# Attention values loaded for two head pairs at a time, blocks dealt to row halves in order

**Trace summary.** The page is one execution under the profiler, slowest core; times in us unless marked ns, Lnnn a source line. Parts: engine busy times, 40 slices in busy tenths (PEclk is TensorE's granted clock), DMA queues, the critical chain, the costliest instruction groups (busy, mean ns, idle before and its releaser), DMA issues.

```text
span 865.1 us, 16899 instructions
## 1 busy us (share of the span) xinstructions
PE 839.7 (97%) x6196; PEld 718.0 (83%) x6196; DVE 540.2 (62%) x785; ACT 501.6 (58%) x895; POOL 203.0 (23%) x280
## 2 busy tenths in 40 slices
PE   7888989999999999999999999999999999999998
PEld 4667767788888888888888989998998998999997
DVE  7878867999999999999986543233223223223222
ACT  4778767888898889888975442222223222223222
POOL 8667864921110041520010002002002002001000
PEclk9999999999999999999999999999999999999999
DMA  8677887278577567431010002002002001000000
GB/s 233 195 210 221 264 242 278 77 259 293 195 260 255 185 174 242 113 88 51 25 53 10 1 2 74 1 1 73 0 0 73 0 0 45 28 0 12 25 1 36
DMA packets 45348, 92.84 MB, mean 107 GB/s; under 512 B 4808, under 2 KB 24408, under 8 KB 41184
## 3 DMA queue, kind: packets, MB, share of 16 engines
q1 hardware_dynamic: 35232, 44.10, 17.5%
q0 software_dynamic: 9872, 47.53, 15.5%
q10 hardware_dynamic: 176, 0.31, 0.1%
HBM read 73.12 MB, written 18.81 MB: 106 GB/s over the span
## 4 chain that ended last, share of the span: by engine, by line
PE 85%; POOL 7%; issue 3%; DVE 2%; SPq 1%; DMA 1%; ACT 1%; POOLq 0%; DVEq 0%; ACTq 0%
PE banks L1088 77%; PE banks L1150 2%; POOL pin L604 1%; PE banks L1095 1%; SPq L451 1%; DMA vwin<-in_vtok 1%; POOL vpool L612 1%; POOL pool_a L592 1%; POOL pool_a L595 1%; POOL vpool L613 1%; PE banks L1170 1%; PE banks L1070 1%; DVE elo L1849 1%; POOL qd L593 1%; POOL kd L596 1%
## 5 line engine op out<-in xcount | busy, mean ns | idle before, releaser
L1849 DVE TENSOR_TENSOR elo<-wslot,ehi 128x1024 fp32r<-128x1024 f32 x196 | 237.4, 1226 | 18.9 <-ACT ehi L1403 12.2
L1403 ACT ACTIVATE ehi<-wslot 128x1024 fp32r (+1 forms) x196 | 205.9, 1059 | 18.7 <-PE banks L1088 17.7
L1943 DVE SCALAR_TENSOR_TENSOR fg<-fraw 128x384 f32<-128x384 f32 x96 | 53.5, 558 | 220.1 <-ACT fraw L1527 220.1
L1527 ACT ACTIVATE fraw<-banks 128x384 f32<-128x384 f32 x96 | 47.2, 492 | 234.6 <-PE banks L1088 234.6
L1088 PE MATMUL banks<-zhi,winhi 128*128 (+1 forms) x384 | 131.5, 342 | 0.2 <-DVE winlo L1867 0.2
L1088 PE MATMUL banks<-zhi,winlo 128*128 (+1 forms) x384 | 129.4, 337 | 0.0
L1088 PE MATMUL banks<-zlo,winhi 128*128 (+1 forms) x384 | 129.1, 336 | 0.0
L1088 PE MATMUL banks<-wouthi,flo 128*128 128x512 f32 x288 | 114.1, 396 | 0.0
L1088 PE MATMUL banks<-woutlo,fhi 128*128 128x512 f32 x288 | 113.7, 395 | 0.0
L1088 PE MATMUL banks<-wouthi,fhi 128*128 128x512 f32 x288 | 112.1, 389 | 0.5 <-issue 0.3
L823 POOL DMA_INDIRECT out_x<-o_sb,row_tok x15 | 14.6, 976 | 318.6 <-ACT o_sb L1518 315.6
(11 more groups left out here) (233 smaller groups left out, 1414.4 us busy)
## 6 DMA issues: line engine op xcount, KB each, us to landing
wslot<-in_w POOLq DMA_DIRECT2D x24, 1024.0 KB, 6.9
wslot<-in_w SPq DMA_DIRECT2D x8, 1024.0 KB, 7.9
xr<-xs SPq DMA_DIRECT2D x25, 272.0 KB, 3.1
ys<-y_sb SPq DMA_DIRECT2D x25, 256.0 KB, 3.2
qb<-in_qT SPq DMA_DIRECT2D x16, 288.0 KB, 4.0
vq<-in_vtok SPq DMA_DIRECT2D x32, 144.0 KB
kb<-in_kT SPq DMA_DIRECT2D x15, 288.0 KB, 5.2
winraw<-in_win POOLq DMA_DIRECT2D x4, 768.0 KB, 5.1
```

The lines of the kernel that those rows point to most:

```text
L1403: act.activation(ehi[:, ring_at(k), :], wslot[:, chunk_cols(offs[dt], matrix, half, c)], ACT.Copy).then_inc(s_ehi, 1)
L1527: act.activation(fraw[:, f % 2, :], banks[:, f % 2, 0:TB], ACT.Copy).then_inc(s_fhev, 1)
L1849: dve.tensor_tensor(elo[:, ring_at(k), :], wslot[:, chunk_cols(offs[dt], matrix, half, c)], ehi[:, ring_at(k), :].bitcast(F32), ALU.subtra ...
L1943: dve.scalar_tensor_tensor(out=fg[:, f % 2, :], in0=fraw[:, f % 2, :], scalar=0.01, in1=fraw[:, f % 2, :], op0=ALU.mult, op1=ALU.max).then ...
```

**Timings so far.**

| | us |
|---|---|
| median of 3 runs | 866.22 (864.3 to 869.19) |
| profiled execution, its own time | 866.78 |
| profiled execution, span | 865.1 |
| PE busy in the span | 839.7 (97%) |
| DVE, ACT, POOL busy | 540.2, 501.6, 203.0 |
| DMA packets, of them under 512 B, under 2 KB | 45348, 4808, 24408 |
| PE wait on the `vwin` loads, 0 to 330 us | 4.3, in 4 waits |

**Reference program.**

```python
# q, k, v: (4, 8, 576, 64); factor = 4
q_d, k_d, v_d = (t.reshape(B, H, S // 4, 4, D).mean(axis=3) for t in (q, k, v))
out_d = sm_attn(q_d, k_d, v_d)                       # full attention on pooled tokens
out_up = np.repeat(out_d, 4, axis=2)
mask = np.abs(pos[:, None] - pos[None, :]) < 4       # local band
out_local = softmax(where(mask, scale * q @ k.T, -1e9)) @ v
attn_out = out_up + out_local

x = attn_out.transpose(0, 2, 1, 3).reshape(2304, 512)
e = argmax(normalised(x) @ normalised(expert_emb).T / tau)
y = gate * (relu(x @ w1[e]) @ w2[e])                 # 8 experts, 1024 hidden

h = y @ w_in; out = maximum(0.01 * h, h) @ w_out     # 2048 hidden
```

**Patch.**

- Values are loaded for two pairs (256 columns, rows of 1 KB) at a time, into two `vwin` and two `vq` buffers. A load of windows is four transfers for two pairs, and `vq` two transfers for two pairs.
- `vq` now lies in the upper half of the second matrix of the second expert's weight slot, so the third quarter of that expert's weights waits for the last `pool_v`.
- Blocks 0 to 5 go to one half of the key partitions and 6 to 11 to the other, so each output bank holds a contiguous half of the sequence, and the addition of the pooled output on VectorE reads and writes contiguous stretches.
- `add_v` stands behind the reciprocals for every pair.
- Three of the early weight quarters are issued in steps 6, 8 and 12 instead of 7, 10 and 13.

```diff
-        vwin = put("vwin", [KHI, 3, NST, 2 * D])
-        vq = [put("vq0", [KD, 2, FACTOR, 2 * D])]
+        vwin = put("vwin", [KHI, 2, NST, 4 * D])
...
+        vq = at("vq", [KD, 2, 2, FACTOR, 4 * D], F32, LOW + SLOTB + SLOTB // 2)
...
-        QUARTER_AT = (4, 7, 10, 13)
+        QUARTER_AT = (4, 6, 8, 12)
...
+            def load_v(m):
+                b, half = divmod(m, NP_ // 2)
+                cols = slice(half * 4 * D, (half + 1) * 4 * D)
+                for a, j, n in ((0, 0, 1), (0, 1, NST - 1), (1, NST, NST - 1), (1, NJ - 1, 1)):
+                    src = vtok[b, WIN[j]:WIN[j] + NKW, cols]
+                    src = bass.AP(tensor=src.tensor, offset=src.offset, ap=[[DM, NKW], [QB * DM, n], [1, 4 * D]])
+                    sp.dma_start(vwin[a * QM:a * QM + NKW, m % 2, j % NST:j % NST + n, :], src).then_inc(s_vw[m % 2], 16)
+
+            def load_vq(m, c0, c1, landed):
+                b, half = divmod(m, NP_ // 2)
                 for c in range(2):
...
+                    rows = vtok[b, c * KD * FACTOR:(c + 1) * KD * FACTOR, half * 4 * D + c0:half * 4 * D + c1]
+                    sp.dma_start(vq[:, m % 2, c, :, c0:c1], rows.rearrange("(p r) n -> p r n", r=FACTOR))\
+                        .then_inc(landed, 16)
...
-            load_vq(0)
+            load_vq(0, 0, 2 * D, s_vq_first)
+            load_vq(0, 2 * D, 4 * D, s_vq[0])
             load_v(0)
...
-                if s == 0:
-                    load_vq(1)
-                if s < 2:
-                    load_v(s + 1)
-                if 2 <= s:
-                    sp.wait_ge(s_vp, s - 1)
-                    load_vq(s)
-                if s >= 4:
-                    sp.wait_ge(s_o6, s - 3)
-                    load_v(s - 1)
+                if s % 2:
+                    if s + 1 < NPAIR:
+                        if s >= 3:
+                            sp.wait_ge(s_vp, s - 1)
+                        load_vq((s + 1) // 2, 0, 4 * D, s_vq[(s + 1) // 2 % 2])
+                    if s >= 3:
+                        if s >= 5:
+                            sp.wait_ge(s_o6, s - 3)
+                        load_v((s - 1) // 2)
                 if s in QUARTER_AT:
                     load_quarter(*divmod(QUARTER_AT.index(s), 4))
             load_quarter(1, 0)
-            sp.wait_ge(s_o6, NPAIR - 3)
-            load_v(NPAIR - 1)
             load_quarter(1, 1)
+            sp.wait_ge(s_vp, NPAIR)
             sp.wait_ge(s_wfirst[1], 32)
             load_quarter(1, 2)
...
                 def block(i, j, stop=False):
-                    st, r = divmod(j, 2)
+                    a, idx = divmod(j, NST)
+                    st, r = idx // 2 * 2 + a, idx % 2
...
                         for a, bank in ((0, OA), (1, OB_)):
-                            j = 4 * e + 2 * a + r
+                            idx = 2 * e + r
+                            j = a * NST + idx
...
-                if 2 < g < NPAIR - 1:
-                    add_v(g - 1)
                 dve.wait_ge(s_exp, g + 1)
...
                 dve.reciprocal(r, r).then_inc(s_rs, 1)
-                if g in (1, 2):
+                if 0 < g < NPAIR - 1:
                     add_v(g - 1)
...
                 for a, bank in ((0, OA), (1, OB_)):
-                    m = dve.tensor_tensor(x[:, :, a], bank[:, 0:NE * QSLOT].rearrange("p (e n r) -> p e n r", e=NE, r=FACTOR),
-                                          od[:, :, a], ALU.add)
+                    part = slice(a * KD, (a + 1) * KD)
+                    m = dve.tensor_tensor(x[:, part], bank[:, 0:S // 2].rearrange("p (n r) -> p n r", r=FACTOR), od[:, part],
+                                          ALU.add)
```

More of the change, by code:

```diff
@@ L161, in build @@
         squares = put("squares", [NQ, 2, DM])
-        vq.append(put("vq1", [KD, 2, FACTOR, 2 * D]))
         put = packer(LOW + 3 * SLOTB, MISC)
@@ L268, in build @@
         s_qk = [sem(f"s_qk{i}") for i in range(3)]
-        s_vw = [sem(f"s_vw{i}") for i in range(3)]
+        s_vw = [sem(f"s_vw{i}") for i in range(2)]
         s_pool_tmp = sem("s_pool_tmp")
@@ L274, in build @@
         s_vq = [sem(f"s_vq{i}") for i in range(2)]
+        s_vq_first = sem("s_vq_first")
         s_vp = sem("s_vp")
@@ L378, in build @@
         OA, OB_, XROW = banks[:, 5, :], banks[:, 6, :], banks[:, 7, :]
-        QSLOT = 2 * QB
-        OD_AT = NE * QSLOT
+        OD_AT = S // 2
         R_AT = 3 * SD
@@ L439, in load_qk @@
                     sp.dma_start(kb[:, g % 3, :], kT[b, p]).then_inc(s_qk[g % 3], 16)
[L441 to L462, removed]
+            def load_v(m):
[7 more added lines that the diff above has]
+                b, half = divmod(m, NP_ // 2)
                 for c in range(2):
-                    rows = vtok[b, c * KD * FACTOR:(c + 1) * KD * FACTOR, p * 2 * D:(p + 1) * 2 * D]
-                    sp.dma_start(vq[g % 2][:, c, :, :], rows.rearrange("(p r) n -> p r n", r=FACTOR))\
-                        .then_inc(s_vq[g % 2], 16)
+                    rows = vtok[b, c * KD * FACTOR:(c + 1) * KD * FACTOR, half * 4 * D + c0:half * 4 * D + c1]
+                    sp.dma_start(vq[:, m % 2, c, :, c0:c1], rows.rearrange("(p r) n -> p r n", r=FACTOR))\
+                        .then_inc(landed, 16)
             def load_quarter(e, n):
@@ L606, in pool_v @@
             def pool_v(g):
-                gp.wait_ge(s_vq[g % 2], 32 * (g // 2 + 1))
+                m = g // 2
+                if g:
+                    gp.wait_ge(s_vq[m % 2], 32 * (m // 2 + 1))
+                else:
+                    gp.wait_ge(s_vq_first, 32)
                 if g >= 2:
                     gp.wait_ge(s_dv, g - 1)
-                v4 = vq[g % 2]
+                v4 = vq[:, m % 2, :, :, g % 2 * 2 * D:(g % 2 + 1) * 2 * D]
                 gp.tensor_tensor(vpool[:, g % 2, 0], v4[:, 0, 0:2, :], v4[:, 0, 2:4, :], ALU.add)
@@ L970, in outputs @@
                 pe.wait_ge(s_dv, g + 1)
-                pe.wait_ge(s_vw[g % 3], 96 * (g // 3 + 1))
+                pe.wait_ge(s_vw[g // 2 % 2], 64 * (g // 4 + 1))
                 if g:
@@ L985, in outputs @@
                                 h = slice(i * D, (i + 1) * D)
-                                m = pe.matmul(bank[h, e * QSLOT + r * QB:e * QSLOT + (r + 1) * QB],
-                                              vwin[keys, g % 3, 2 * e + r, h], pT[keys, g % 2, i, at:at + QB],
-                                              start=True, stop=True)
+                                m = pe.matmul(bank[h, idx * QB:(idx + 1) * QB],
+                                              vwin[keys, g // 2 % 2, idx, g % 2 * 2 * D + i * D:g % 2 * 2 * D + (i + 1) * D],
+                                              pT[keys, g % 2, i, at:at + QB], start=True, stop=True)
                 m.then_inc(s_o6, 1)
@@ L1649, in add_down @@
                     dve.wait_ge(s_xt, 2 * (g - 2))
-                x = xT[:, g % 3, :].rearrange("p (e a n r) -> p e a n r", a=2, e=NE, r=FACTOR)
-                od = od_sb[:, g % 2, :].rearrange("p (e a n) -> p e a n", a=2, e=NE).unsqueeze(4)\
-                    .broadcast_to([P, NE, 2, QSLOT // FACTOR, FACTOR])
+                x = xT[:, g % 3, :].rearrange("p (n r) -> p n r", r=FACTOR)
+                od = od_sb[:, g % 2, :].unsqueeze(2).broadcast_to([P, SD, FACTOR])
                 for a, bank in ((0, OA), (1, OB_)):
-                    m = dve.tensor_tensor(x[:, :, a], bank[:, 0:NE * QSLOT].rearrange("p (e n r) -> p e n r", e=NE, r=FACTOR),
-                                          od[:, :, a], ALU.add)
+                    part = slice(a * KD, (a + 1) * KD)
+                    m = dve.tensor_tensor(x[:, part], bank[:, 0:S // 2].rearrange("p (n r) -> p n r", r=FACTOR), od[:, part],
+                                          ALU.add)
                 m.then_inc(s_xa, 1)
```

**Estimate beforehand.** The prediction took a GpSimd-VectorE ring to bound attention steps under 8, with TensorE next; 4 us from opening it, 0.5 us from window waits and 1 us from the last load gave 5.5 us, so 860.7 us, range 856.5 to 865.5 us.

**After the run.** New time over old: 1.0145, so slower.

The changed kernel takes 879.92 us, the median of 4 runs (875.96 to 881.78), against 867.44 us of the kernel before beside it (4 runs, 864.3 to 869.19). The ratio is 1.0145, with a 95% interval of 1.0116 to 1.0174. It is slower, by 12.5 us.

A forecast was written before the change was run, and what follows sets the result against it.

The forecast's parts named there:

- TensorE's waits for windows: Attention stage: 3.2 us in two waits, taken away by the new loads, mostly inside steps already counted, so 0.5 us gained.
- The gain of 4 us: Attention steps under 8: 0.8 us saved in each of some five steps by moving the addition behind the reciprocals.
- The ring of GpSimd and VectorE: Attention steps under 8: VectorE awaits pooled values about 2.1 us, GpSimd awaits reciprocals up to 2.7 us; a step takes 7.1 us.
- TensorE's 6.13 us, with small gaps between its groups, becomes the limit: Attention steps under 8: TensorE's busy time bounds the step once the addition moves, about 6.3 us instead of 7.1 us.
- Rows of 1 KB lighten the transfers: Value loads in the attention stage: half the packets and fewer issues, removing TensorE's waits for windows, 0.5 us added.
- The sum for the other side: Attention stage: q and k held back 1 us in every second step, eating the gain and ending at 871 us.
- the strongest way to the other side: Attention loads: two-pair bursts and closer weight quarters delay q and k, 871 us; slower by over 0.5% had chance 0.08.
- the last load: End of the attention stage: last windows, awaited 0.98 us by the last outputs, come with the pair before, gaining 1 us.
- The contiguous addition: VectorE's addition of pooled output, 0.82 us for two, claimed to be worth nothing on the path.

**Why the prediction was wrong.**

The kernel was forecast to gain 5.5 us and lost 12.5 us. The main cause is the way the values are loaded, for two pairs at once in rows of 1 KB: with them loaded for one pair at a time, in rows of 512 bytes, and all else of the change kept, the kernel took 869.36 us in place of 879.92 us. The prediction's sum counted these loads as a relief (half the packets, 0.5 us for TensorE's waits for windows) and put their cost at nothing. That is the step that failed for the loss. The gain of 4 us failed on its own.

**The ring of GpSimd and VectorE opens: true, and worth nothing.** The prediction said that GpSimd and VectorE hold each other up in a ring, and that with VectorE's addition of pooled values behind the reciprocals a step falls from 7.1 to about 6.3 us, with TensorE as the limit, 4 us in all. Steps of 6.06 to 6.5 us did come. But the kernel before with only that order changed took 867.78 us against 868.03 us (ratio 0.9988 to 1.0031). The step that failed is "TensorE's 6.13 us, with small gaps between its groups, becomes the limit". Until two thirds of the stage it nearly did, for 2.15 us of the 4 (the scores of pair 10, counted from 0, were reduced at 68.00 us in place of 70.15 us). Then the loading of values was the limit: in that run GpSimd waited 2.17 us for rows of values, and TensorE waited 3.22 us for the pooled values made from them and 2.27 us for windows. Those steps took 11.2 and 8.4 us and gave the gain back. The profile of before had hinted at it with waits of TensorE for windows in single steps while the ring still held the pace down. The prediction counted these waits as something that its loads would remove, and they were the next limit.

**Rows of 1 KB lighten the transfers: wrong.** The prediction counted on half the packets of values and fewer issues. There were 9,961 fewer, and the queue that carries them was as busy: 151.9 us of 16 engines against 151.4 us. In the first 125 us a packet of 512 bytes took a median of 27 ns before, and one of 1,024 bytes 55 ns after. The same bytes take the same time in either size. The page "DMA: Bandwidth & Descriptors" of the Trainium skill (Specifications) puts the least transfer for full rate at 512 B. By that rule nothing was to be had above it, and the packets of this trace agree.

**The sum for the other side does not come out.** The prediction's way to a loss was that the two-pair loads hold back q and k of the next pair by 1 us in every second step, which it added up to 871 us. Sixteen steps give 8 us, which is 868.7 us on top of 860.7 us with the gain kept, and about 874 us on top of 866.22 us with no gain.

**Values of two pairs at once: the main cause of the loss.** The prediction had this only as the strongest way to the other side, outside its sum, with 871 us; a loss of over 0.5% had a chance of 0.08. That q and k of the next pair are held back came true, once and at the start. Loading values for one pair at a time, with all the rest of the change kept, brought the time from 879.92 to 869.36 us, from 1.0145 to 1.0016 (0.9965 to 1.0067) of the kernel before. The new loads with the old place of the addition stayed at 880.6 us, and the old places of the weight quarters at 881.8 us. Going back to one pair at a time also went back to rows of 512 bytes, so a part of the rows' size in the loss is not ruled out; by the transfer times above they cost the same. Where the time went was not in the sum:

- At the start q and k of pair 3 stood behind the values of two pairs. k landed 9.6 us after its issue, GpSimd waited 6.18 us and TensorE 6.98 us, and the third step took 13.2 us for 6.4 us before. With pair 1's values issued behind them the step took 7.9 us and the kernel 876.87 us. That is a quarter to a third of the loss (3.1 us by the medians, 4.3 us by the two ratios).
- TensorE paused four times with no wait that the profile shows (3.60, 1.39, 1.43 and 2.83 us, against 0.93, 0.99 and 0.78 us before), by the trace because it had run out of instructions. These pauses stand at multiples of 256 recorded instructions from each other, and each ends 1.3 to 1.6 us after a packet of the instruction queue. With the first expert's 4 MB of weights also taken out of the loop that walks over the pairs, only 1.16 and 0.62 us were left, at a faster pace, and the last scores were 17.3 us earlier than with them. That kernel was run once. So it is shown that the long pauses come and go with the load of values and weights; that instructions wait behind it is the reading that fits. In what order a transfer engine serves its queues no run shows. The page "DMA: Bandwidth & Descriptors" of the Trainium skill (Queues, rings and completion order) says that an engine takes turns between its queues, a packet at a time, where a packet typically holds some 9 to 17 descriptors. By that rule instructions would wait for the packets that other queues have in turn on their engine. No run here measures that wait by itself.
- In the wait of 6.98 us and after the pauses of 3.60, 1.43 and 2.83 us the granted clock fell to its lower level, 1.2 GHz. From 8.5 to 125 us its mean was 0.91, against 1.00 before; over these 116.5 us that is some 10 us of full clock, an estimate of the most that it can have cost. At a mean of 0.62 a step with 156 matmuls took 9.00 us, and the step behind it with 157 at full clock 6.10 us. So the pause of 3.60 us cost 2.9 us more.

How the rest of the 12.5 us divides between the pauses, the clock and the late starts of steps stays open, as they overlap.

**The waits for windows and the last load: small, and right in kind.** The prediction gave them 0.5 and 1 us. TensorE's waits for windows are gone in the changed kernel, and from the last scores to the gathering of rows for the experts it was 1.9 us shorter.

**The contiguous addition is worth nothing on the path: right, within the measurement.** VectorE's two additions still take 0.82 us, and the kernel that keeps them and loads one pair at a time is level with the kernel before (0.9965 to 1.0067).

**What to carry to other kernels.**

In this kernel, with the transfer engines busy for seven to eight tenths of the stage, it counted when bytes were asked for and what they stood in front of, and not the number of packets: fewer, larger loads with the same bytes were a loss. Before an opened ring is counted as a gain, look for single waits on transfers in the steps of before, since a faster pace runs into them. Unexplained pauses of TensorE inside a run of matmuls should be held against the packets of the instruction queue, and the steps behind them read with their granted clock.

**What was not expected of the hardware.**

- Packets of 512 and of 1,024 bytes of values cost nearly the same per byte: medians of 27 and 55 ns, in the first 125 us 39.6 us of 16 engines for 10.03 MB of values before, and 39.6 us for 9.81 MB after.
- TensorE's instruction stream shares the transfer engines. Its pauses stand at multiples of 256 recorded instructions, and the count of packets of 16,384 bytes fits one for each 256: 19 such packets for 5,031 recorded TensorE instructions before 125 us in the kernel before, 17 for 4,595 in the changed one. The longest pause behind a late one was 0.99 us in the kernel before and 0.91 us with its loads and the new order, 1.68 us with one pair at a time on the changed kernel, and between 2.37 and 4.40 us in the four kernels that load two pairs at once with the weights in the loop.
- The lower clock level followed some pauses of TensorE and not others. With one pair at a time it came after a pause of 1.22 us, and in the kernel before waits of 1.51 and 1.65 us for windows were followed by full clock. From 8.5 to 125 us the mean granted clock was 1.00 in the kernel before and 0.91 in the changed one.
